# Chunked attention, routed experts and an ELU layer on one core: padding by zeroed regions, five routing groups, and new orders at the handovers

**Trace summary.** How to read it: one execution, slowest core, us unless ns; L and a number is a source line. 1 busy time by engine, 2 the same in 40 slices (tenths; PEclk the granted TensorE clock), 3 DMA queues, 4 the chain that set the end, 5 groups by cost and what they waited for, 6 DMA issues and landing times.

```text
span 1028.4 us, 16483 instructions
## 1 busy us (share of the span) xinstructions
PE 983.7 (96%) x5904; PEld 808.5 (79%) x5905; DVE 445.8 (43%) x794; ACT 266.7 (26%) x458; POOL 176.4 (17%) x124
## 2 busy tenths in 40 slices
PE   6999788999999999989999999999999999999995
PEld 5988666888888888867888888888888888888884
DVE  5677661222222222235554544545454454545443
ACT  2444322222222222221222222222222222222220
POOL 4032329000372900055000100100010010001001
PEclk9999889999999999998999999999999999999998
DMA  8999664311133521212000101100110100001001
GB/s 292 313 338 337 239 203 134 123 41 43 45 128 122 163 82 41 82 61 93 1 23 19 41 1 42 37 5 1 41 41 0 41 20 20 0 0 41 1 1 41
DMA packets 30285, 84.72 MB, mean 82 GB/s; under 512 B 4512, under 2 KB 4512, under 8 KB 30240
## 3 DMA queue, kind: packets, MB, share of 16 engines
q1 hardware_dynamic: 17488, 47.83, 14.2%
q0 software_dynamic: 8192, 29.39, 8.6%
q10 hardware_dynamic: 4560, 6.88, 1.8%
HBM read 62.54 MB, written 21.54 MB: 82 GB/s over the span
## 4 chain that ended last, share of the span: by engine, by line
PE 91%; DVE 2%; DMA 2%; issue 1%; ACT 1%; POOL 1%; SPq 0%; DVEq 0%; POOLq 0%; ACTq 0%
PE duo L788 9%; PE duo L789 9%; PE duo L790 9%; PE solo L677 5%; PE solo L679 5%; PE solo L678 5%; PE duo L661 5%; PE duo L663 5%; PE duo L662 5%; PE solo L796 4%; PE duo L798 4%; PE solo L798 4%; PE duo L796 4%; PE solo L797 4%; PE duo L797 4%; PE duo L670 2%
## 5 line engine op out<-in xcount | busy, mean ns | idle before, releaser
L788 PE MATMUL duo<-mem_r,W 128*128 128x512 f32 x384 | 154.2, 402 | 2.3 <-DVE mem L1300 2.3
L789 PE MATMUL duo<-mem_r,W 128*128 128x512 f32 x384 | 152.2, 396 | 0.0
L790 PE MATMUL duo<-mem_r,W 128*128 128x512 f32 x384 | 151.4, 394 | 0.0
L963 ACT ACTIVATE mem<-mem 128x512 f32<-128x512 f32 x96 | 60.7, 632 | 285.7 <-DVE mem L1295 285.7
L1295 DVE TENSOR_SCALAR mem<-duo 128x512 f32<-128x512 f32 x96 | 66.3, 690 | 135.6 <-PE duo L790 135.2
L523 POOL DMA_INDIRECT out<-staging,mem x24 | 23.4, 974 | 515.0 <-DVE staging L1286 511.0
L1302 DVE TENSOR_TENSOR mem_r<-mem,mem_r 128x512 fp32r<-128x512 f32 x96 | 66.6, 694 | 66.9 <-ACT mem_r L965 66.9
L965 ACT ACTIVATE mem_r<-mem 128x512 fp32r<-128x512 f32 x96 | 60.6, 632 | 122.2 <-DVE mem L1300 122.2
L677 PE MATMUL solo<-W,mem_r 128*128 (+1 forms) x208 | 86.1, 414 | 3.6 <-issue 2.9
L661 PE MATMUL duo<-W,mem_r 128*128 (+1 forms) x200 | 81.6, 408 | 6.9 <-DVE mem_r L1136 6.9
L788 PEld LDWEIGHTS duo<-mem_r,W 128*128 128x128 f32 x384 | 72.8, 190 | 19.1 <-issue 2.8
(11 more groups left out here) (193 smaller groups left out, 1489.4 us busy)
## 6 DMA issues: line engine op xcount, KB each, us to landing
W_plain<-in_qk SPq DMA_DIRECT2D x48, 312.0 KB, 5.1
W_plain<-in_v SPq DMA_DIRECT2D x48, 260.0 KB, 4.6
staging<-in_moe_w POOLq DMA_DIRECT2D x8, 1024.0 KB, 7.2
mem<-xs SPq DMA_DIRECT2D x27, 257.0 KB, 2.7
ys<-mem ACTq DMA_DIRECT2D x26, 256.5 KB, 3.7
mem<-ys SPq DMA_DIRECT2D x6, 1026.0 KB, 5.3
W_plain<-in_moe_w SPq DMA_DIRECT2D x4, 1024.0 KB, 10.4
staging<-in_moe_w_in POOLq DMA_DIRECT2D x4, 1024.0 KB, 7.1
```

The source lines that it names most:

```text
L788: nc.tensor.matmul(psA[f % 2], w_in_at(0, kk, f), gxh[j][:, kk, :], start=(kk == 0), stop=False)
L789: nc.tensor.matmul(psA[f % 2], w_in_at(0, kk, f), gxl[j][:, kk, :], start=False, stop=False)
L790: done = nc.tensor.matmul(psA[f % 2], w_in_at(1, kk, f), gxh[j][:, kk, :], start=False, stop=(kk == KD - 1))
```

**Starting point.**

| what | before |
|---|---|
| time, median of 3 runs (lowest to highest) | 1032.3 us (1031.64 to 1032.51) |
| the profiled execution's own time | 1030.18 us |
| its span in the profile | 1028.4 us |
| mean granted TensorE clock (1 is 2.4 GHz) | 0.982 |
| TensorE busy with matmuls | 983.7 us (96% of the span) |
| VectorE, ScalarE, GpSimd busy | 445.8, 266.7, 176.4 us |
| share of the chain that ended last that is TensorE | 91% |
| attention's last score matmul starts | 101.2 us |
| the first rows of the expert stage are in SBUF | 114.0 us |
| longest wait of TensorE after 174 us and before its end | 2.8 us |
| last matmul over, span over | 1016.6 us, 1028.4 us |

**Reference program.**

```python
def _attn_ref(q, k, v, mem_k, mem_v):          # q, k, v: (4, 8, 768, 64); 8 memory keys and values
    chunk, left_ctx, right_ctx = (32, 16, 8)
    for c in range(nc):
        k_full = np.concatenate([mem_k, k_ctx], axis=2)
        scores = scale * np.matmul(q_c, k_full.transpose(0, 1, 3, 2))
        ...
        out[:, :, c_start:c_end] = np.matmul(softmax, v_full)

def _moe_ref(x, modality_id, w_gate, modality_bias, w1, w2):   # x: (3072, 512), E = 8, F = 1024
    logits = x @ w_gate + modality_bias[modality_id]
    e_idx = np.argmax(logits, axis=1)
    ...
    for e in range(E):
        mask = e_idx == e
        h = np.maximum(x[mask] @ w1[e], 0.0)
        out[mask] = gate_w[mask, None] * (h @ w2[e])

def _moe2_ref(x, w_in, w_out):                 # w_in: (512, 2048), w_out: (2048, 512)
    h = x @ w_in
    g = np.where(h > 0.0, h, np.exp(np.minimum(h, 0.0)) - 1.0)
    return g @ w_out
```

**Patch.** Seven edits. (1) The eight zero blocks are written to the head of each region, 128 rows each, by SyncE during attention (one ahead of the loads of each of tiles 4 to 11), from columns that GpSimd zeroes; the scatters and ScalarE's first weight copy wait for them. The blocks at the regions' ends are gone. (2) An expert's last item starts 128 rows before the end of its region instead of at a multiple of 128 (but never ahead of the region), so that it overlaps the item before it and repeats those rows; where a region holds fewer than 128 rows the zeros at its head are read. (3) Tokens are routed in groups of 8, 4, 4, 4 and 4 tiles. (4) At the start of the expert stage the loading of item 2 goes into the middle of the second layer of item 0, and items 1 and 2 are interleaved as all later ones are; ScalarE copies the third weight piece after the input of item 1, and VectorE's low part of item 1's hidden rows comes later. (5) At its end the last item's hidden rows are transposed before the first rows of the third stage, and two of those tiles' transposes go into the middle of its second layer. (6) The minus one of the ELU moves from VectorE to ScalarE (a Copy with a bias). (7) In the last group `down` lags by three slices, and the last three slices are then done row tile by row tile; the wait for the last four stores moves from GpSimd to SyncE.

```diff
-ROUTES = ((0, 8), (8, 8), (16, 4), (20, 4))
+ROUTES = ((0, 8), (8, 4), (12, 4), (16, 4), (20, 4))
 N_ROUTES = len(ROUTES)
 R_MAX = max(n for _, n in ROUTES)
-FIRST_ROUTE = 1
+FIRST_ROUTE = 2
 X_BUFS = 12
-ROUTE_STEPS = (14, 16, 15, 14)
+ROUTE_STEPS = (14, 15, 14, 14, 14)
 ROUTE_BASE = tuple(sum(ROUTE_STEPS[:b]) for b in range(N_ROUTES))
 ROUTE_OF = {at + t: (b, t) for b, (at, n) in enumerate(ROUTES) for t in range(n)}
 LOGITS_AT, RANKS_AT = ({at + n - 1 + lag: b for b, (at, n) in enumerate(ROUTES)} for lag in (2, 3))
...
         scattered = [sem(f"scattered{n}") for n in range(X_BUFS)]
-        pads_known, pads_written = sem("pads_known"), sem("pads_written")
...
@@ -341,6 +340,11 @@
         def _(sp):
             for g in range(N_TILES):
                 j = g % NBUF
+                if NBUF <= g < NBUF + E:
+                    e = g - NBUF
+                    if e == 0:
+                        sp.wait_ge(pad_zero, 1)
+                    sp.dma_start(xs[REGION * e:REGION * e + P, :], pad).then_inc(pads_written, 16)
                 if g < NBUF:
                     sp.wait_ge(keys_zero[j], 2)
                 else:
@@ -378,11 +382,6 @@
                 sp.wait_ge(tags_ready, i - 1)
                 load(i, j)
-            sp.wait_ge(pads_known, 1)
-            for e in range(E):
-                row = sp.value_load(pad_row[0:1, e:e + 1], min_val=0, max_val=XS_ROWS - P)
-                sp.dma_start(xs[bass.ds(row, P), :], x[:, PAD_SLOT, :]).then_inc(pads_written, 16)
-            sp.wait_ge(pads_written, 16 * E)
             for n in range(X_BUFS):
                 sp.wait_ge(scattered[n], 32)
...
                 sp.dma_start(gx, ys[bass.ds(n * T, T), :].rearrange("(t p) d -> p t d", p=P)).then_inc(gx_loaded, 16)
+            for t in range(GROUP):
+                sp.wait_ge(res_stored[t], 16 * N_GROUPS)
         @block.gpsimd
...
+            nc.gpsimd.memset(pad, 0.0).then_inc(pad_zero, 1)
             index(preference, [[0, R_MAX], [-1, E]], base=E)
             index(region_start, [[REGION, E], [0, R_MAX]])
...
+            pool.wait_ge(pads_written, 16 * E)
             for b in range(N_ROUTES):
                 scatter(b)
...
-            def store(n, j):
+            def store(n, j, final=False):
                 for t in range(GROUP):
                     wait_alone(pool, res_ready, GROUP * n + t + 1, pool_seen)
                     nc.gpsimd.indirect_dma_start(
                         out=out[:, :], out_offset=bass.IndirectOffsetOnAxis(ap=ids[j][:, t:t + 1], axis=0),
                         in_=res[t], in_offset=None).then_inc(res_stored[t], 16)
-                for t in range(GROUP):
+                for t in range(0 if final else GROUP):
                     wait_alone(pool, res_stored[t], 16 * (n + 1), pool_seen)
                     pool.sem_inc(res_free, 1)
             pool.sem_inc(res_free, GROUP)
-            with pool.Fori(0, N_GROUPS // 2) as m:
+            with pool.Fori(0, N_GROUPS // 2 - 1) as m:
                 for u in range(2):
                     store(2 * m + u, u)
+            store(N_GROUPS - 2, 0)
+            store(N_GROUPS - 1, 1, final=True)
...
@@ -679,12 +684,15 @@
                     done = nc.tensor.matmul(psY[j][:, :], hl[:, kk, :], w_high, start=False, stop=(kk == KF - 1))
                 return done
-            def layer2(i, j, rank):
+            def layer2(i, j, rank, between=None):
                 pe.wait_ge(hh_ready, i + 1)
                 pe.wait_ge(hl_ready, i + 1)
                 pe.wait_ge(split_done, 2 * PIECES * rank + 2 * PIECES)
-                layer2_part(j, offset_of(rank) + 2 * HALF, 0, KF).then_inc(layer2_done, 1)
+                if between is not None:
+                    layer2_part(j, offset_of(rank) + 2 * HALF, 0, KF // 2)
+                    between()
+                layer2_part(j, offset_of(rank) + 2 * HALF, 0 if between is None else KF // 2, KF).then_inc(layer2_done, 1)
...
@@ -727,21 +735,12 @@
             layer1(1, RANK, 0)
             turn_h(0, 0)
             layer1(1, RANK, 1)
-            layer2(0, 0, 0)
-            turn_h(1, 1)
-            layer2(1, 1, 0)
-            turn_rows(2, 0, 1)
+            layer2(0, 0, 0, between=lambda: turn_rows(2, 0, 1))
             pe.wait_ge(item_ranks_known, 1)
             items = items_of(pe)
-            rank = rank_of(2)
-            pe.wait_ge(split_done, 2 * PIECES * rank + PIECES)
-            pe.wait_ge(xh_ready, 3)
-            pe.wait_ge(xl_ready, 3)
-            layer1(0, offset_of(rank), 0)
-            layer1(0, offset_of(rank), 1)
-            turn_rows(3, 1, 1)
+            item(2, 0, 1, before_rank=0)
             with pe.Fori(1, N_ITEMS // 2 + 1) as m:
...
-            turn(0, 0)
-            turn(0, 1)
+            rank = rank_of(items - 1)
             pe.wait_ge(h_moved, 1)
             for kk in range(KF):
                 done = nc.tensor.transpose(psHT[:, kk // 4, P * (kk % 4):P * (kk % 4) + P], h[0][:, P * kk:P * kk + P], ident)
             done.then_inc(h_turned, 1)
-            turn(0, 2)
-            turn(0, 3)
-            rank = rank_of(items - 1)
+            turn(0, 0)
+            turn(0, 1)
             pe.wait_ge(hh_ready, items)
             pe.wait_ge(hl_ready, items)
             pe.wait_ge(y_ready, items)
             pe.wait_ge(split_done, 2 * PIECES * rank + 2 * PIECES)
-            layer2_part(0, offset_of(rank) + 2 * HALF, 0, KF).then_inc(layer2_done, 1)
+            layer2_part(0, offset_of(rank) + 2 * HALF, 0, KF // 2)
+            turn(0, 2)
+            turn(0, 3)
+            layer2_part(0, offset_of(rank) + 2 * HALF, KF // 2, KF).then_inc(layer2_done, 1)
             def up(n, j, f):
...
                         done.then_inc(row_done, 1)
             def group(n, j, first=False, final=False):
+                lag = 3 if final else 2
                 for f in range(KF2):
                     up(n, j, f)
-                    if f >= 2:
-                        down(n, f - 2)
-                    elif not first:
+                    if f >= lag:
+                        down(n, f - lag)
+                    elif not first and f < 2:
                         down(n - 1, KF2 - 2 + f)
...
@@ -825,11 +826,13 @@
                     group(2 * m + 1 + u, (1 + u) % 2)
             n = N_GROUPS - 1
             group(n, n % 2, final=True)
-            down(n, KF2 - 2)
-            pe.wait_ge(gh_ready, KF2 * (n + 1))
-            pe.wait_ge(gl_ready, KF2 * (n + 1))
             for t in range(GROUP):
-                down_rows(n, KF2 - 1, t).then_inc(row_done, 1)
+                for f in range(KF2 - 3, KF2):
+                    if t == 0:
+                        pe.wait_ge(gh_ready, KF2 * n + f + 1)
+                        pe.wait_ge(gl_ready, KF2 * n + f + 1)
+                    done = down_rows(n, f, t)
+                done.then_inc(row_done, 1)
...
             high_x(0, 0)
+            act.wait_ge(pads_written, 16 * E)
             high_w(0)
             weigh(N_ROUTES - 1)
             high_w(1)
             relu(0, 0, 0)
-            high_w(2)
             relu(0, 0, 1)
             high_x(1, 1)
+            high_w(2)
             high_w(3)
             relu(1, 1, 0)
             high_h(0)
             relu(1, 1, 1)
+            high_x(2, 0)
+            relu(2, 0, 0)
             high_h(1)
-            high_x(2, 0)
+            relu(2, 0, 1)
+            high_x(3, 1)
...
             store(0)
-            relu(2, 0, 0)
-            relu(2, 0, 1)
-            high_x(3, 1)
...
             last_h = mem[:, bass.ds(area_a[0] + F * ((items + 1) % 2), F)]
             act.wait_ge(h_ready, items * 2)
             nc.scalar.activation(h[0], last_h, ACT.Copy).then_inc(h_moved, 1)
+            high_h(items - 1)
             high_gx(0, 0, 0)
             high_gx(0, 0, 1)
             store(items - 2)
-            high_h(items - 1)
             high_gx(0, 0, 2)
             high_gx(0, 0, 3)
             store(items - 1)
...
                     nc.scalar.activation(g, g, ACT.Exp).then_inc(exp_done, 1)
+                    act.wait_ge(exp_done, s)
+                    nc.scalar.activation(g, g, ACT.Copy, bias=-1.0).then_inc(exp_less_one, 1)
...
-            nc.vector.tensor_tensor(pad_row, n_e, region_row, ALU.add).then_inc(pads_known, 1)
             c.link(nc.vector.tensor_tensor(more, n_e.unsqueeze(2).to_broadcast([1, E, N_TILES]), multiples, ALU.is_gt))
             c.link(nc.vector.tensor_reduce(tiles_e, more, AX.X, ALU.add))
             c.link(nc.vector.tensor_tensor(tiles_rest, tiles_e, not_first, ALU.mult))
...
             nc.vector.tensor_scalar(live[:, 0:1], end_rest[:, E - 1:E], tiles_first, None, ALU.add).then_inc(live_known, 1)
             c.link(nc.vector.tensor_tensor(end_e, end_rest, not_first, ALU.mult))
             c.link(nc.vector.tensor_scalar(end_e, end_e, tiles_first, None, ALU.add))
             c.link(nc.vector.tensor_tensor(start_e, end_e, tiles_e, ALU.subtract))
```

(43 more changed lines are left out.)

**Effect.** Run time stayed within half a per cent, down by 0.42%.

| what | before | after |
|---|---|---|
| time, median of 20 runs each (lowest to highest) | 1031.97 us (1027.66 to 1035.47) | 1027.85 us (1021.12 to 1031.8) |
| ratio, 95% interval | | 0.9958 (0.9942 to 0.9975) |
| the profiled execution's own time, its span | 1030.18, 1028.4 us | 1026.79, 1025.0 us |
| mean granted clock | 0.982 | 0.989 |

What follows compares the result with a forecast made beforehand. TensorE, busy for 96% of the span, was taken as the bound. The terms +4 - 6.7 - 2 - 2.8 - 2 gave -9.5 us, taken as -8.5 us for waits that reappear: 1023.8 us, range 1018.5 to 1029.0 us.

Steps and rivals of the forecast that it cites:

- TensorE is busy for 96% of the span: Whole kernel: the change can win TensorE's idle times at the handovers and lose time in attention, where transfers are nearly full.
- Attention loses 4 us: Attention, tiles 4 to 11: plus 3 us for the zero blocks' transfers and plus 1 us for the fifth routing chain.
- the bytes of the zero blocks: Attention: 2.06 MB cost 6.1 us of transfer at 340 GB/s, about half absorbed by input buffers and idle 6%: plus 3 us.
- the fifth routing chain: Attention: it repeats what the first chain did to TensorE, 0.8 us idle of 9 us: plus 1 us.
- The first handover gains 6.7 us: Start of expert stage: 1.8 + 3.5 + 2.4 = 7.7 us from shorter or hidden waits, less about 1 us for item 1's later low part.
- 2 us more by the clock: First handover: fewer pauses should spare one or two of the stretches at the half clock, minus 2 us.
- Moving ScalarE's copy of the weight piece: First handover: ScalarE's copy of a weight piece leaves the chain, a gain of 1.8 us.
- The handover to the third stage gains 2.8 us: Handover to the third stage: the change hides its 2.8 us wait.
- The minus one is off the path: The ELU's minus one: taken to be off the path, with no term in the sum.
- The end gains 2 us: End: stores were issued until 4.2 us behind the last matmul; finished by rows, only one is left behind it: minus 2 us.

**Why the prediction was half right.**

The main cause of the measured outcome: the intended edits were worth about 13 us, and the removal of one eight-column table gave back some 8 us of it, 7 of them visible as pace. With eight unused columns put in its place, and nothing else, the changed kernel takes 1018.63 us instead of 1027.85 us (0.9882 instead of 0.9958 of the kernel before, each measured beside its own runs of that kernel; the ratios' difference is 7.8 us). The kernel before with nothing changed but its table moved away takes 1038.75 us instead of 1031.42 us. The pace carries it: an item 12.48 to 12.55 us, a slice of the third stage 5.53 to 5.61 and 5.62 to 5.66 us, which over 26 items and 96 slices is 0.07 x 26 + 5.1 = 6.9 us (5.1 us is the difference of the whole third stage between the changed kernel, 550.0 us, and the one with the columns back, 544.9 us).

The 0.9 us between 6.9 and 7.8 us is less than the intervals of the two ratios leave open. The two traces differ by 8.6 us: the pace, and 1.6 us at the handover to the third stage (18.4 against 16.8 us), where TensorE ran 3.4 us at 1.2 GHz in the one and none in the other, behind the same wait of 2.3 us. These 1.6 us aren't the shift's: with the addresses of the changed kernel, but seven of its zero blocks cut to one row, that handover took 16.8 us as well.

Point by point, each step of the prediction against what was found:

- **TensorE is busy for 96% of the span, so what can be won are its idle times, and what can be lost is time in attention.** This is the step that failed. Time was lost while TensorE was busy without a pause and at the full clock: 1741 matmuls started between 600 and 1000 us instead of 1759. No term of the sum was for it. The Trainium skill, in SBUF — State Buffer, section "Specifications (TRN2)", gives 16-byte cachelines and a penalty for each crossing to a new one; a move by 32 bytes leaves the position in such a line as it was, so by that figure alone nothing would change, and here the measurement decides otherwise.
- **Attention loses 4 us, 3 for the bytes of the zero blocks and 1 for the fifth routing chain.** Right in kind, small by 1.3 us: in the traces it lost 5.3 us. With the blocks cut to one row for seven regions it lost 1.1 us, so 1.8 MB of the bytes cost 4.2 us, where 3 us were put down for all of them; that the routing chain costs the 1.1 us isn't shown, as two kernels with the same attention differ by 2.4 us. The account of the bytes as transfer time, half absorbed by the buffers, isn't what the trace shows. The whole delay is there early: 1.5 us by the outputs of tile 4, 5.7 us by those of tile 6, and still 5.7 us at tile 9, though the last two of the eight blocks were issued in between (42.5 and 46.6 us). The step of 4.1 us between tiles 5 and 6 is one wait of 2.2 us and, behind it, 3.4 us at 1.2 GHz, which cost 1.7 us; with the short blocks neither is there. That 5.7 us come close to the 6.1 us put down for the whole transfer is thus partly luck. (A block is 128 rows of 514 floats, so the eight are 2.1 MB and not 2.06, and the transfer 6.2 us.) Whether the blocks would be cheaper spread over more tiles wasn't tried.
- **The first handover gains 6.7 us, and 2 us more by the clock.** It gained 6.0 us in all, and the clock gave none of them. All of it came with the new order of items 0 to 2: the 46.3 us from the second layer of item 0 to the sixth item's transposes became 40.3 us, TensorE's idle time in them fell from 6.2 to 0.8 us, and the mean granted clock was 0.96 both times. Ahead of them it rose from 0.78 to 0.83, where it won nothing. Moving ScalarE's copy of the weight piece (forecast: 1.8 us) gave nothing: the second layer of item 0 starts 25.0 us behind the stage's first transpose in both kernels, because VectorE's own chain ends there. Its timelines, before and after:

```profile
133.30 4.47 DVE L1130 TENSOR_TENSOR W<-W_plain,W 128x2048 fp32r<-128x2048 f32 x2
137.70 1.20 DVE L1141 TENSOR_TENSOR mem_r<-duo,mem_r 128x1024 fp32r<-128x1024 f32 x1
```

```profile
138.58 4.49 DVE L1136 TENSOR_TENSOR W<-W_plain,W 128x2048 fp32r<-128x2048 f32 x2
142.99 1.22 DVE L1147 TENSOR_TENSOR mem_r<-duo,mem_r 128x1024 fp32r<-128x1024 f32 x1
```

  The low weight parts and the low hidden part stand 19.3 us behind the stage's first transpose (114.0 and 119.3 us) both times, behind a long run of small table operations. The chain of waits before named the copy because that was the piece it passed through at 126.9 us; VectorE was next in line with no slack. And a new wait of 0.8 us came up for the second layer of item 1 (until 172.4 us), released by a store: the result rows have one buffer, and ScalarE's queue holds the ReLU of the next item behind the store that waits for it. ScalarE's timeline after:

```profile
160.89 0.38 ACTq L889 DMA_DIRECT2D ys<-mem  x1
167.72 0.20 ACT L886 ACTIVATE mem<-mem 128x1 f32 x1 [7.58 <-DVE mem L1158]
...
169.20 0.60 ACT L877 ACTIVATE mem<-duo 128x512 f32<-128x512 f32 x1 [1.27 <-issue]
```

  The store of item 0 is issued at 160.9 us, takes 5.5 us to land, and only then can VectorE write item 1's rows, ScalarE store them and go on to the ReLU at 169.2 us.
- **The handover to the third stage gains 2.8 us.** It gained 2.7 us, and that the number fits is partly luck. The wait of 2.8 us is gone, but the second layer of the last item now waits 2.3 us there. The rest came by the clock, for which the sum had nothing here: of the 21.1 us before, 6.8 us stood at 1.2 GHz (mean 0.84), of the 18.4 us after, 3.4 us (mean 0.91). With the eight columns put back none did, and the handover took 16.8 us.
- **"The minus one is off the path."** Wrong, and in the kernel's favour by about 3 us. It is off the path where GpSimd is idle. In the first two slices of the third stage GpSimd still splits weights, and VectorE's minus one then lasted 2.80 and 3.25 us instead of 0.43 us before the change. TensorE felt it: `up` waited 2.3 us for the slice that it held up, and 3.4 us at 1.2 GHz followed; in the changed kernel both are gone. With the operation put back on VectorE the stretch from first `up` to last matmul took 553.1 us instead of 550.0 us, with a wait of 2.2 us in it. Two kernels with equal addresses, the kernel before and the changed one with the eight columns put back, differ by nearly as much there: 547.7 and 544.9 us. The group's row of the kernel before (shortest, median and longest of 96, in ns) shows it where a mean doesn't:

```profile
L1298 DVE TENSOR_SCALAR mem<-mem x96: 426/427/3250, 472.9 to 1009.6; 128x512 f32<-128x512 f32 x96
```

  The two long ones, and then GpSimd's subtractions beside them, in the kernel before:

```profile
472.89 2.80 DVE L1298 TENSOR_SCALAR mem<-mem 128x512 f32<-128x512 f32 x1 [0.70 <-ACT mem L963]
479.48 3.25 DVE L1298 TENSOR_SCALAR mem<-mem 128x512 f32<-128x512 f32 x1 [0.70 <-ACT mem L963]
```

```profile
470.82 4.58 POOL L515 TENSOR_TENSOR W<-staging,W 128x2048 fp32r<-128x2048 f32 x1
477.53 4.92 POOL L515 TENSOR_TENSOR W<-staging,W 128x2048 fp32r<-128x2048 f32 x1
```

  The Trainium skill, in SBUF — State Buffer, section "Who interferes with whom", says that a `tensor_scalar` in a two-port mode and a GpSimd operation lock each other out of a shared port pair for a whole instruction; the trace agrees, as the two long ones end 0.3 us behind the end of GpSimd's subtraction (475.69 behind 475.40 us, 482.73 behind 482.45 us).
- **The end gains 2 us.** It gained 3.8 us: 1.8 by the order of the last stores, as forecast (from the start of the last matmul to the end of the last issue 4.6 us before, 2.9 us after), and 2.0 behind the last issue (7.6 to 5.6 us), where the waits for the four stores moved from GpSimd to SyncE. The stretch behind the start of the last matmul took 12.2 us in both kernels with the old end and 8.4 us in all six with the new one; which part of the edit gave the 2.0 us wasn't tried.

So the size came out at half, and inside the range, by misses of opposite sign: nearly 7 us of pace, 1.3 us of attention and some 3 us of the first handover on the one side; 3 us of the minus one and 2 us behind the last store on the other. The range held by this luck and not because the sum had the right terms.

**What to carry to other kernels.**

When a small table is added or removed ahead of large buffers, hold the buffers' start addresses fixed (here the places 0 and 64 bytes away were faster than those 32 bytes away, so try several), or the layout is a second, hidden change; where TensorE is busy throughout, compare the matmuls started per microsecond, as the busy share can't show a slower pace. Bytes moved into a stretch whose transfers are nearly full (DMA share 0.92 to 1.00) aren't hidden by input buffers of four tiles: 1.8 MB of them cost 4.2 us here, part of it by the stretch at the lower clock that followed one wait. Look at the longest of a group's durations and not only at its mean: two operations of 96, seven and eight times as long as the others at a handover, were worth 3 us.

**What the runs showed of the hardware.**

- The start addresses of buffers in SBUF change TensorE's pace by 1 to 2% at the full clock: 12.32, 12.48, 12.52 and 12.55 us per item at starts +64, 0, +32 and -32 bytes from where they were, and 5.53 to 5.61 us per slice of the third stage. The expert stage's paces changed though its streamed weights stayed in place. ScalarE's and VectorE's durations stayed the same (0.632 and 0.692 us).
- A VectorE `tensor_scalar` of 128x512 float32 beside GpSimd's subtraction lasted 2.76 to 3.25 us instead of 0.43 us, while GpSimd's subtraction took 4.58 us the first time and 4.88 or 4.92 us the second, against 4.56 to 4.62 us in the changed kernel. In the changed kernel the collision moved to the ELU's low part, a subtraction of two SBUF operands, which lasted 3.45 us once instead of 0.69 us; no wait of TensorE for it shows in the trace.
